# Reordering weight splits around the first gathers and the first activations of a routed mixture-of-experts kernel

**Profiler page.** The page is one execution under the profiler, slowest core; times in us unless marked ns, Lnnn a source line. Parts: engine busy times, 40 slices in busy tenths (PEclk is TensorE's granted clock), DMA queues, the critical chain, the costliest instruction groups (busy, mean ns, idle before and its releaser), DMA issues.

```text
span 1391.0 us, 27885 instructions
## 1 busy us (share of the span) xinstructions
PE 1370.9 (99%) x10213; PEld 1201.4 (86%) x10213; DVE 989.9 (71%) x1492; ACT 672.7 (48%) x1163; POOL 182.1 (13%) x329
## 2 busy tenths in 40 slices
PE   8999999998999999999999999999999999999999
PEld 6777777777888888899898989889898989989897
DVE  7888888865877777798756657884756687584762
ACT  5777777763666666665323324442322444142320
POOL 3222222212122222251000000200000020000000
PEclk9999999999999999999999999999999999999999
DMA  4322323214988889942120312311120322111111
GB/s 93 69 66 60 68 61 70 54 27 124 332 289 280 283 293 303 345 160 107 62 96 28 119 61 77 136 61 61 61 103 26 128 74 93 61 62 62 59 61 46
DMA packets 170165, 160.67 MB, mean 116 GB/s; under 512 B 89808, under 2 KB 122672, under 8 KB 170096
## 3 DMA queue, kind: packets, MB, share of 16 engines
q1 hardware_dynamic: 163072, 140.65, 32.1%
q0 software_dynamic: 5824, 18.83, 3.8%
q10 hardware_dynamic: 1200, 0.26, 0.1%
HBM read 143.58 MB, written 16.12 MB: 115 GB/s over the span
## 4 chain that ended last, share of the span: by engine, by line
PE 94%; DVE 2%; ACT 1%; issue 1%; DMA 1%; POOL 0%; SPq 0%; ACTq 0%; DVEq 0%; POOLq 0%
PE front L1224 6%; PE front L1223 6%; PE front L1222 6%; PE back L818 6%; PE back L1152 6%; PE back L1154 6%; PE back L1153 6%; PE front L843 4%; PE front L1092 3%; PE front L1094 3%; PE front L1093 3%; PE back L1223 3%; PE back L1224 3%; PE back L1222 3%; PE front L856 2%; PE front L1154 2%
## 5 line engine op out<-in xcount | busy, mean ns | idle before, releaser
L1152 PE MATMUL back<-x2h,w1h 128*128 128x384 f32 x480 | 160.8, 335 | 0.2 <-DVE two L1940 0.2
L1154 PE MATMUL back<-x2h,w1l 128*128 128x384 f32 x480 | 160.5, 334 | 0.0
L1153 PE MATMUL back<-x2l,w1h 128*128 128x384 f32 x480 | 160.4, 334 | 0.0
L1224 PE MATMUL front<-dn_h,h2l 128*128 128x512 f32 x384 | 149.8, 390 | 0.0
L1223 PE MATMUL front<-dn_l,h2h 128*128 128x512 f32 x384 | 149.7, 390 | 0.0
L1222 PE MATMUL front<-dn_h,h2h 128*128 128x512 f32 x384 | 149.6, 389 | 0.0
L1498 ACT COPY one<-front 128x384 f32<-128x384 f32 x48 | 22.6, 472 | 206.7 <-PE front L1154 197.8
L772 POOL DMA_INDIRECT out<-rows,out_i x15 | 20.0, 1334 | 698.2 <-DVE rows L1932 696.4
L818 PEld LDWEIGHTS back<-vv,pt 128*64 128x64 f32 x2840 | 89.3, 137 | 13.1 <-issue 13.1
L818 PE MATMUL back<-vv,pt 128*64 128x65 f32 x2840 | 100.2, 224 | 0.0
L1816 DVE TENSOR_TENSOR w1l<-w1r,w1h 128x1024 fp32r<-128x1024 f32 x84 | 97.6, 1218 | 0.0
(11 more groups left out here) (296 smaller groups left out, 3625.2 us busy)
## 6 DMA issues: line engine op xcount, KB each, us to landing
early<-in_moe_w SPq DMA_DIRECT2D x64, 512.0 KB
ring<-in_moe_w SPq DMA_DIRECT2D x64, 512.0 KB
w1r<-in_moe_w SPq DMA_DIRECT2D x48, 512.0 KB, 3.7
dn_r<-in_moe_w SPq DMA_DIRECT2D x48, 512.0 KB, 5.8
tokens_x<-x_nat SPq DMA_DIRECT2D x16, 288.0 KB, 4.5
raw<-in_q SPq DMA_DIRECT2D x32, 128.0 KB, 2.6
vv<-in_v SPq DMA_DIRECT2D x32, 128.0 KB, 2.2
raw<-in_k SPq DMA_DIRECT2D x30, 128.0 KB, 2.7
```

Source lines behind the costliest of these rows:

```text
L1152: pe.matmul(to[:, 0:CH], w1h[:, w, kk, fs], x2h[:, x, kk, :], start=start and kk == 0, stop=False, skip_group_check=not start)
L1153: pe.matmul(to[:, 0:CH], w1h[:, w, kk, fs], x2l[:, x, kk, :], start=False, stop=False, skip_group_check=not start)
L1154: last = pe.matmul(to[:, 0:CH], w1l[:, w, kk, fs], x2h[:, x, kk, :], start=False, stop=kk == 1, skip_group_check=not start)
L1224: last = pe.matmul(to, h2l[:, f, ts], w2_block(dn_h, f), start=False, stop=n == KF - 1)
```

**Old kernel.**

| what | value |
|---|---|
| median of 3 runs | 1392.62 us (1392.1 to 1394.78) |
| profiled execution, its own time | 1392.69 us |
| profiled execution, span | 1391.0 us |
| PE busy | 1370.9 us (99%) |
| PEld busy | 1201.4 us (86%) |
| DVE busy | 989.9 us (71%) |
| ACT busy | 672.7 us (48%) |
| POOL busy | 182.1 us (13%) |
| chain that ended last | PE 94%, DVE 2%, ACT 1%, issue 1%, DMA 1% |

**Computes.**

```python
# attention: only scores within tau of the row's maximum are kept
scores = scale * np.matmul(q, k.transpose(0, 1, 3, 2))
thresh = np.max(scores, axis=-1, keepdims=True) - tau
scores = np.where(scores >= thresh, scores, -1000000000.0)
x = softmax(scores) @ v                      # then reshaped to 2304 x 512
# routed experts: one of 8 for each token
expert_idx = np.argmax(x @ w_gate, axis=1)
for e in range(8):
    xe = x[expert_idx == e]
    ye = np.maximum(xe @ w1[e], 0.0) @ w2[e]
    out[expert_idx == e] = gate_w[expert_idx == e, None] * ye
# dense experts: all 4 for every token
for e in range(4):
    out2 += p[:, e:e + 1] * (np.maximum(x @ w1[e], 0.0) @ w2[e])
```

**Modification.** The 36 lines of the diff do two things in the first routed slot and leave all other slots as they are. GpSimd clears one element, `sent`, after it has issued both gathers of slot (0, 0), and VectorE waits for that before its first `w_lo`. Pieces 4 to 7 of the first slot, which ScalarE and VectorE split behind activation blocks 0, 2, 4 and 6, are now split behind blocks 2, 3, 5 and 6; piece 3 stays behind block 0.

```diff
@@ -83,6 +83,7 @@
+BEHIND = {0: 3, 2: 4, 3: 5, 5: 6, 6: 7}
@@ -160,6 +161,7 @@
+        sent = keep("sent", [1, 1])
@@ -733,6 +735,7 @@   (GpSimd)
             wait(pool, s_idx, 1)
             gather(0, 0)
+            pool.memset(sent[:], 0.0).then_inc(s_sent, 1)
             gather(0, 1)
@@ -1465,9 +1468,9 @@   (ScalarE, slot)
                 for f in range(KF):
                     relu_hi(j, f, tiles_of(m, b) * P)
-                    if first and f == 0:
-                        w_hi(j, 3)
-                    if f % 2 == 0:
+                    if first and f in BEHIND:
+                        w_hi(j, BEHIND[f])
+                    elif not first and f % 2 == 0:
                         w_hi(j, 4 + f // 2)
@@ -1885,9 +1888,9 @@   (VectorE, slot)
                 for f in range(KF):
                     relu_lo(j, f, tiles_of(m, b) * P)
-                    if first and f == 0:
-                        w_lo(j, 3)
-                    if f % 2 == 0:
+                    if first and f in BEHIND:
+                        w_lo(j, BEHIND[f])
+                    elif not first and f % 2 == 0:
                         w_lo(j, 4 + f // 2)
@@ -1899,6 +1902,7 @@   (VectorE, before the slots)
+            dve.wait_ge(s_sent, 1)
             for i in range(2):
                 w_lo(0, i)
             x_lo(xt_c, s_x2, 0, 0)
```

More of the change, by code:

```diff
@@ L406, in build @@
         s_pick, s_far, s_ha, s_hv = sem("s_pick"), sem("s_far"), sem("s_ha"), sem("s_hv")
-        s_sum, s_idx, s_wake = sem("s_sum"), sem("s_idx"), sem("s_wake")
+        s_sum, s_idx, s_wake, s_sent = sem("s_sum"), sem("s_idx"), sem("s_wake"), sem("s_sent")
         s_gw, s_occ, s_ones, s_cnt, s_cidx = sem("s_gw"), sem("s_occ"), sem("s_ones"), sem("s_cnt"), sem("s_cidx")
```

**Predicted.** The prediction took TensorE, busy 99% of the span, to bound the kernel. Gains of 0.8 us (second gather) and 1.6 us (block 5) sum to 2.4 us, forecasting 1390.2 us, range 1388.8 to 1392.0 us.

**After the run.** Change in run time: -0.19%.

The changed kernel takes 1390.42 us (median of 15 runs, 1389.41 to 1391.8) against 1392.62 us (median of 15, 1391.01 to 1397.44): the ratio is 0.9981, with a 95% interval of 0.9974 to 0.9988. That is 2.2 us (0.16%) by the medians and 0.19% by the ratio given, which is not that of the two medians: inside 0.2%, and clear of zero. The profiled execution took 1389.51 us, with a span of 1387.8 us.

The account below looks back on a forecast made before the run.

Parts of the forecast that it names:

- a sum of two gains: First routed slot: 0.8 us from the wait for the second gather plus 1.6 us from block 5's wait, 2.4 us together.
- the larger term: Up projection, block 5: the wait for the low activation of block 1 goes, counted as 1.6 us of the sum.
- The second gather's issue is stretched by the low part beside it: Slot (0, 0), GpSimd: if overlap with VectorE's low part stretches the issue, 1.98 us falls to 1.12 to 1.23 us.
- It gives 0.8 us: Start of the first slot: data, transposes and weight pieces 2 to 7 move up by about 0.8 us.
- The held low parts cost nothing: VectorE: both low parts run from near 335.3 to 337.8 us, ending about 1 us before the activations' low parts.
- Activation 1 ahead of piece 4 removes the wait in block 5, 1.4 to 1.7 us: Up projection: the low activation of block 1 follows piece 3, ready near when TensorE wants it; 1.4 to 1.7 us go.
- Pieces 5 to 7 are not late for the down projection: First slot: the down projection starts late enough for the weight pieces that are pushed back.
- the slower time that was feared from late pieces: Late memset signal, low parts overrun, pieces 5 to 7 stall the down projection: 3 us net, near 1395.6 us; slower 0.04.
- Nothing behind takes it back: After the two gains: nothing behind should take back the 2.4 us, as TensorE stays the limit.

Follow-up runs that it names:

- the split landing and 18 fillers: Changed kernel with a separate semaphore for the first gather's landing, so tile 0 can be transposed alone, and 18 filler transposes instead of 30: 1389.84 us.
- the changed kernel again: The changed kernel run once more with no edit, beside the kernel before on the same chip: 1390.63 us against 1392.44 us, ratio 0.9986.

**Why the prediction was right.**

The forecast was 1390.2 us, as a sum of two gains that nothing takes back; the measured median is 1390.42 us against 1392.62 us, inside the forecast range and inside 0.2%. The main cause is the new order of the weight pieces. In the profiles it took 2.21 us from the part between the up projection's start and the next slot (24.53 to 22.32 us, and 22.34 us with the order alone), and holding VectorE's first two low parts until both gathers were issued took 0.63 us from the part ahead of it. Of the kernel's whole time the runs with one part alone say less. With the order alone the kernel took 1390.81 us, 1.63 us under the 1392.44 us of the kernel before on the same chip; with the hold on the low parts alone 1391.49 us, 0.95 us under; with both 1390.63 us, 1.81 us under. The parts add up to 2.6 us where both together give 1.8, and each median scatters by some tenths, so it cannot be said whether they are fully additive. By the ratios given with the intervals they are 0.9991 and 0.9993 apart and 0.9986 together, with intervals of 0.0009 either way: the times alone settle neither the sum nor which part is the larger.

That the sum of 2.4 us came so near to the median's 2.2 us is partly luck. In the two profiles the slot gave 0.63 + 2.21 = 2.84 us, and the wait that made up the larger term was between 0.62 and 1.67 us in three profiles of the old order.

**The second gather's issue is stretched by the low part beside it: right.** The issue took 1.98 us before and 0.98 us with the hold. The cause is now shown rather than guessed: two extra adds on VectorE with both inputs in SBUF brought it back to 1.71 us, and the same adds with one input in PSUM left it at 0.98 us. The Trainium skill, "SBUF — State Buffer", section "Who interferes with whom", says that a VectorE instruction with two SBUF inputs contends with a GpSimd instruction that reads SBUF, while one with at most one such input does not outside certain fast modes; these runs agree.

**It gives 0.8 us: slightly too large.** The issue shrank by 1.0 us, more than the 0.75 to 0.86 us assumed. The third gather's 1.12 us, which served as a measure, was itself lengthened: it began while the second low part ran (335.25 to 336.48 us) and ended 0.84 us after it, and with nothing beside it a third gather took 0.96 us. But the start of the up projection after the first gather moved by 0.63 us, 8.68 to 8.05 us; in three further profiles with the hold and 30 fillers it was 7.92 to 7.97 us. The data now needed longer after the issue: 2.73 us (334.70 to 337.43 us) instead of 2.34 us (335.90 to 338.24 us). Seven further profiles in which TensorE waited for that data repeat this. With a stretched issue it took 2.40 to 2.47 us in four, and with a short one 2.60, 2.62 and 2.84 us in three. That the second transfer then runs closer behind the first is a likely reason, but it was only argued.

**The held low parts cost nothing: right.** They ran from 334.82 to 337.18 us, and VectorE then idled 1.56 us before the activations. With the hold behind all three gathers the low parts started at 337.18 us and the time from the first gather to the next slot was still 30.26 us, against 30.37 us. The stretch moved to the third gather, 1.12 to 1.88 us, and nobody waited for it.

**Activation 1 ahead of piece 4 removes the wait in block 5, 1.4 to 1.7 us: right in kind; its size was that of one execution.** The wait of 1.67 us is gone, and the part from the up projection's start to the next slot fell by 2.21 us in the profiles. The rest over 1.67 us is partly TensorE's restart: the first matmul behind a wait is followed after 0.23 us, the others after 0.11 to 0.12 us, and in the old profile that happened twice, since block 7 started behind activation 3 as well. The wait is no constant. In three profiles with the old order it was 1.67, 1.50 and 0.62 us, and each time it equalled the start of piece 4's high part, which waits for the transfer, less 4.38 or 4.39 us. With the order alone piece 4 started 6.84 us after the up projection, by the same rule a wait of about 2.5 us in the old order, and TensorE waited for nothing. In the profiles at hand the new order takes the transfer's scatter off the path; the old one added it to the time.

**Pieces 5 to 7 are not late for the down projection: right.** No wait of TensorE is recorded there with the new order, and from the first matmul of the down projection to the next slot it is 10.97 or 10.98 us in all thirteen profiles, so the slower time that was feared from late pieces, 3 us net, did not show. Moving piece 4 back by one activation only, with piece 5 still behind activation 2, left 0.41 us of waiting in block 7, so piece 5 had to be moved too.

**Nothing behind takes it back: right.** From the next slot's first matmul to the end of the span it is 1025.4 us before and 1025.25 us after.

What the prediction did not see is that single executions differ by as much as the change. The first gather's issue began between 332.1 and 334.1 us. In a second profile of the changed kernel the granted clock was 0.50 from 332 to 338 us; the 30 filler transposes took 6.22 us instead of 3.47 and ended an estimated 0.6 us after the landing, and the up projection started 8.59 us after the first gather instead of 8.05. That is most of the hold's gain, gone in that execution. It may be one reason why the medians differ by 2.2 us and the profiled executions by 3.2 us; but with 18 fillers instead of 30 the kernel took 1390.42 us (ratio 0.9983, against 0.9981 and 0.9986 with 30, not run side by side), so the fillers' count is not shown to be what costs it.

**What to carry to other kernels.**

When operations share one in-order queue, put the short one that the bottleneck engine needs ahead of the long one that waits for a transfer; a wait that ends with a transfer is as long as the transfer is late, so one profile of it is one sample. The issue of an indirect DMA from GpSimd was lengthened by 0.7 to 1.0 us by a VectorE instruction with two SBUF inputs, so on a critical path hold that instruction back or give it an input in PSUM. To locate a change of 2 us in 1400, measure between fixed events on the bottleneck engine in several profiles; the whole span mixes in what happened ahead of it.

**What the runs showed of the hardware.**

- An indirect gather of 128 rows took 0.96 to 0.98 us to issue when nothing disturbed it (the first one 1.23 us), and 1.71 to 1.98 us beside a 1.23 us VectorE instruction with two SBUF inputs. It then ended 0.85 to 0.87 us after that instruction's end in five profiles; a further instruction of the same kind behind it did not add to this. A first gather that began 0.04 us after the start of such an instruction was not lengthened (1.23 us), which is unexplained.
- The granted clock was at the lower level (0.50, 1.2 GHz) in parts of 332 to 338 us in ten of thirteen profiles (0.50 to 0.72 over the stretch) although TensorE was busy with fillers. Ahead of it lies a stretch with small operations and waits between them, in which TensorE was busy for 3.6 to 4.0 of the 6 us from 320 to 326 us and 2.0 to 2.5 of the 3 us from 329 to 332 us. In every profile but one it was 0.99 or 1.00 from 338 us on. The one was that with the split landing and 18 fillers, where the gathers' four transposes took 1.12 us each time.
- The matmuls of 256 columns in the first up projection followed each other after 0.113 to 0.115 us in most profiles, but after 0.118 us throughout in the changed kernel again, in blocks 0 to 6 with piece 4 moved alone, and after 0.117 to 0.118 us in blocks 5 and 6 in the first profile of before, at a granted clock given as 1.00. Over 96 matmuls that is 0.4 us. No run here explains it.
